# A delta-rule scan with two feed-forward layers: where VectorE forms a quad's factors, and ScalarE their roots

**Profile.** One profiled execution on the slowest core, in us unless ns is written; L12 is line 12 of the kernel. 1 busy time (PEld: TensorE's weight loads), 2 busy tenths in 40 slices (PEclk: granted clock), 3 DMA queues, 4 the chain that ended last, 5 costly groups with the idle time before them and its releaser, 6 DMA issues.

```text
span 1100.6 us, 24169 instructions
## 1 busy us (share of the span) xinstructions
PE 1053.8 (96%) x9418; PEld 884.0 (80%) x9418; DVE 665.8 (60%) x1124; ACT 591.8 (54%) x1160; POOL 470.5 (43%) x739
## 2 busy tenths in 40 slices
PE   9688978998999999999999999999999999999998
PEld 6477867988978888888888888888888888888887
DVE  5974676334469888788878879754343433333332
ACT  3644443444579787877777778553333333333322
POOL 5284804784059878777877788300000000000000
PEclk9898888999999999999999999999999999999999
DMA  9968787576522010100101012140101001010000
GB/s 216 205 126 197 165 176 159 104 186 170 133 58 73 15 58 1 58 1 1 59 1 58 1 58 67 34 129 1 58 1 38 21 1 58 1 58 1 4 26 29
DMA packets 177810, 77.17 MB, mean 70 GB/s; under 512 B 139456, under 2 KB 165184, under 8 KB 176576
## 3 DMA queue, kind: packets, MB, share of 16 engines
q1 hardware_dynamic: 167712, 70.90, 26.0%
q10 hardware_dynamic: 9984, 4.72, 1.7%
HBM read 54.63 MB, written 20.71 MB: 68 GB/s over the span
## 4 chain that ended last, share of the span: by engine, by line
PE 79%; DVE 9%; POOL 4%; issue 3%; DMA 2%; ACT 2%; SPq 1%; ACTq 0%; DVEq 0%; POOLq 0%
PE ps L1183 11%; PE ps L1185 11%; PE ps L1184 11%; PE ps L1169 11%; PE ps L1170 11%; PE ps L1171 11%; PE ps L593 2%; PE ps L575 2%; PE ps L568 2%; PE ps L524 2%; DVE scan_x L899 2%; POOL shared L460 2%; POOL scan_x L453 2%; DVE shared L906 1%; PE ps L551 1%
## 5 line engine op out<-in xcount | busy, mean ns | idle before, releaser
L1169 PE MATMUL ps<-x_split,weights 128*128 128x512 f32 x576 | 224.9, 390 | 2.7 <-DVE g_lo L1330 2.2
L1183 PE MATMUL ps<-g_hi,weights 128*128 128x512 f32 x576 | 224.1, 389 | 0.1
L1170 PE MATMUL ps<-x_split,weights 128*128 128x512 f32 x576 | 224.2, 389 | 0.0
L1171 PE MATMUL ps<-x_split,weights 128*128 128x512 f32 x576 | 224.1, 389 | 0.0
L1184 PE MATMUL ps<-g_lo,weights 128*128 128x512 f32 x576 | 224.1, 389 | 0.0
L1185 PE MATMUL ps<-g_hi,weights 128*128 128x512 f32 x576 | 224.1, 389 | 0.0
L1340 DVE TENSOR_TENSOR common<-common 128x512 f32<-128x512 f32 x96 | 66.3, 691 | 135.4 <-ACT common L1242 133.8
L1248 ACT ACTIVATE g_hi<-common 128x512 fp32r<-128x512 f32 x96 | 60.7, 633 | 140.6 <-PE ps L1185 136.2
L1169 PEld LDWEIGHTS ps<-x_split,weights 128*128 128x128 f32 x576 | 108.1, 188 | 26.4 <-DVE g_lo L1330 3.3
L1411 POOL TENSOR_TENSOR common<-common,g_hi 128x512 f32<-128x512 f32 x96 | 124.4, 1295 | 9.1 <-DVE g_hi L1318 9.1
L1404 POOL TENSOR_TENSOR common<-common 128x512 f32<-128x512 f32 x96 | 124.5, 1297 | 8.1 <-POOL common L1397 0.2
(11 more groups left out here) (117 smaller groups left out, 1893.5 us busy)
## 6 DMA issues: line engine op xcount, KB each, us to landing
scan_late<-kq_in SPq DMA_DIRECT2D x10, 896.0 KB, 7.3
shared<-w_in SPq DMA_DIRECT2D x32, 192.0 KB, 2.6
shared<-w_out SPq DMA_DIRECT2D x32, 192.0 KB, 3.2
scan_late<-q_in SPq DMA_DIRECT2D x12, 448.0 KB, 4.6
x_first<-y_t ACTq DMA_DIRECT2D x48, 96.0 KB, 3.2
shared<-x_first SPq DMA_DIRECT2D x6, 768.0 KB, 5.8
x_second<-shared SPq DMA_DIRECT2D x6, 768.0 KB, 4.2
shared<-x_second SPq DMA_DIRECT2D x6, 768.0 KB, 5.8
```

The lines of the kernel that those rows point to most:

```text
L1169: pe.matmul(bank(n), lo, x_hi[:, slot, k, :], start=(k == 0), stop=False)
L1170: pe.matmul(bank(n), hi, x_lo[:, slot, k, :], start=False, stop=False)
L1171: mm = pe.matmul(bank(n), hi, x_hi[:, slot, k, :], start=False, stop=(k == KT - 1))
L1183: pe.matmul(ps_y[m], lo, g_hi[:, d, :], start=(f == 0), stop=False)
```

**Timings so far.**

- median of 3 runs: 1103.64 us (1098.03 to 1106.06)
- the profiled execution: 1102.34 us, span 1100.6 us
- mean granted TensorE clock: 0.978 of full
- TensorE busy: 1053.8 us (96%)
- VectorE busy: 665.8 us (60%)
- ScalarE busy: 591.8 us (54%)
- GpSimd busy: 470.5 us (43%)

**Reference program.**

```python
k_n = k / (np.linalg.norm(k, axis=-1, keepdims=True) + 1e-06)
for t in range(S):                       # S = 768, state is (B, H, 48, 48), starts at 0
    kt, vt, bt = (k_n[:, :, t], v[:, :, t], beta[:, :, t, None])
    y[:, :, t] = np.einsum('bhd,bhde->bhe', q[:, :, t], state)
    v_old = np.einsum('bhde,bhd->bhe', state, kt)
    state = state + bt[:, :, :, None] * np.einsum('bhd,bhe->bhde', kt, vt - v_old)
x = y.transpose(0, 2, 1, 3).reshape(3072, 384)
# first layer, d_ff = 2048
h = x @ w_in
g = (a[0] + a[1] * h + a[2] * h * h + a[3] * h ** 3) / (1.0 + abs(b[0]) * abs(h) + abs(b[1]) * h * h + 1e-06)
x = g @ w_out
# second layer, d_ff = 2048
out = np.maximum(x @ w_in2, 0.0) ** 2 @ w_out2
```

**Modification.** The eight operations of `scales` are no longer split over two steps: all stand in step `scales_step`, ahead of the inversion's six operations instead of behind them. ScalarE's `roots` moves within its step, from behind the cross copy and n to ahead of the cross copy. `scale_v` of quad 2 moves from step 4 to step 5. GpSimd's round 1 no longer waits for the turned inverse of round 0. SyncE stores n of a quad ahead of round 1's inverse where both fall in one step, and stores round 2's inverse in step 15 instead of 13, which also moves the first load of it, `load_inverse(4)`, from step 13 to 15.

```diff
--- before.py
+++ after.py
@@ -63,7 +63,7 @@
     LOADS = 16 * (SUB + 3)
     INV_OPS = 2 * BL - 2
     INV_RING = 3
-    INV_OUT = (None, 6, 13, 23, 28, 36)
+    INV_OUT = (None, 6, 15, 23, 28, 36)
     DVE_ROUND, DVE_STEPS, DVE_OPS = 3, range(12, 22), 6
     POOL_ROUNDS = tuple(r for r in range(1, ROUNDS) if r != DVE_ROUND)
     V_BY_DVE = tuple(range(1, QUADS))
@@ -391,14 +391,14 @@
                 for h in range(6, QUADS):
                     if n == {6: 4, 7: 5, 8: 7}.get(h, 4 * h - 26):
                         load_kq(h)
-                if n == INV_OUT[1] - 1:
-                    store_inverse(1)
                 for h in range(9, QUADS):
                     if n == 4 * h - 26:
                         load_k(h)
                 for h in range(4, QUADS):
                     if n == step_of_quad(h):
                         store_n(h)
+                if n == INV_OUT[1] - 1:
+                    store_inverse(1)
                 for r in range(2, ROUNDS):
                     if n == INV_OUT[r]:
                         store_inverse(r)
@@ -488,8 +488,6 @@
             write_lower(0)
             for r in range(1, ROUNDS):
                 write_lower(r)
-                if r == 1:
-                    pool.wait_ge(inverse_turned, 1)
                 if r in POOL_ROUNDS:
                     invert(r)
             ff.gpsimd(pool)
@@ -788,6 +786,9 @@
                 if n >= 2:
                     take_y(n - 2)
                     take_state(n - 2)
+                for h in range(5, QUADS):
+                    if n == scales_step(h):
+                        roots(norm_chunk(h))
                 if n in X_SPLITS:
                     ff.split_x_hi(act, X_SPLITS.index(n), 0)
                 if n < GROUPS:
@@ -800,11 +801,8 @@
                 if n >= 3 and n % 2 == 1:
                     store_y((n - 3) // 2)
                 for h in range(5, QUADS):
-                    at = square_step(h)
-                    if n == at:
+                    if n == square_step(h):
                         squares(h)
-                    if n == at + 1:
-                        roots(norm_chunk(h))
                 if n == 4 * QUADS - 24:
                     act.preload_act_table_set("natural_log_exp_and_others")
                 if n in W_SPLITS:
@@ -822,34 +820,32 @@
                 dve.wait_ge(sq_ready, h + 1)
                 dve.tensor_reduce(sq_sum[:, QP * h:QP * h + QP], squares_of(h), AX.X, ALU.add).then_inc(sum_ready, 1)
 
-            def scales(c, parts=(0, 1)):
+            def scales(c):
 
                 first, last = NORM_CHUNKS[c][0], NORM_CHUNKS[c][-1]
                 mine = slice(QP * first, QP * last + QP)
                 cols = QP * (last + 1 - first)
                 work = [norm_work[:, i, 0:cols] for i in range(5)]
                 step = NORM * c
-                if 0 in parts:
-                    dve.wait_ge(root_ready, c + 1)
-                    dve.tensor_tensor(work[0], root[:, mine], limits[:, 0:1].to_broadcast([P, cols]),
-                                      ALU.max).then_inc(norm_step, 1)
-                    dve.wait_ge(norm_step, step + 1)
-                    dve.reciprocal(work[1], work[0]).then_inc(norm_step, 1)
-                    dve.wait_ge(norm_step, step + 2)
-                    dve.tensor_tensor(work[2], work[1], sq_sum[:, mine], ALU.mult).then_inc(norm_step, 1)
-                    dve.wait_ge(norm_step, step + 3)
-                    dve.tensor_tensor(work[3], work[2], work[0], ALU.add).then_inc(norm_step, 1)
-                if 1 in parts:
-                    dve.wait_ge(norm_step, step + 4)
-                    dve.scalar_tensor_tensor(out=norm[:, mine], in0=work[3], scalar=0.5,
-                                             in1=limits[:, 1:2].to_broadcast([P, cols]), op0=ALU.mult,
-                                             op1=ALU.add).then_inc(norm_step, 1)
-                    dve.wait_ge(norm_step, step + 5)
-                    dve.reciprocal(work[1], norm[:, mine]).then_inc(norm_step, 1)
-                    dve.wait_ge(norm_step, step + 6)
-                    dve.tensor_tensor(work[4], work[1], beta[:, mine], ALU.mult).then_inc(norm_step, 1)
-                    dve.wait_ge(norm_step, step + 7)
-                    dve.tensor_tensor(key_beta[:, mine], work[4], work[1], ALU.mult).then_inc(scale_ready, 1)
+                dve.wait_ge(root_ready, c + 1)
+                dve.tensor_tensor(work[0], root[:, mine], limits[:, 0:1].to_broadcast([P, cols]),
+                                  ALU.max).then_inc(norm_step, 1)
+                dve.wait_ge(norm_step, step + 1)
+                dve.reciprocal(work[1], work[0]).then_inc(norm_step, 1)
+                dve.wait_ge(norm_step, step + 2)
+                dve.tensor_tensor(work[2], work[1], sq_sum[:, mine], ALU.mult).then_inc(norm_step, 1)
+                dve.wait_ge(norm_step, step + 3)
+                dve.tensor_tensor(work[3], work[2], work[0], ALU.add).then_inc(norm_step, 1)
+                dve.wait_ge(norm_step, step + 4)
+                dve.scalar_tensor_tensor(out=norm[:, mine], in0=work[3], scalar=0.5,
+                                         in1=limits[:, 1:2].to_broadcast([P, cols]), op0=ALU.mult,
+                                         op1=ALU.add).then_inc(norm_step, 1)
+                dve.wait_ge(norm_step, step + 5)
+                dve.reciprocal(work[1], norm[:, mine]).then_inc(norm_step, 1)
+                dve.wait_ge(norm_step, step + 6)
+                dve.tensor_tensor(work[4], work[1], beta[:, mine], ALU.mult).then_inc(norm_step, 1)
+                dve.wait_ge(norm_step, step + 7)
+                dve.tensor_tensor(key_beta[:, mine], work[4], work[1], ALU.mult).then_inc(scale_ready, 1)
 
             def scale_v(h):
                 dve.wait_ge(v_loaded[h % (RING // 4)], 16 * (h // (RING // 4)) + 16)
@@ -964,9 +960,6 @@
             for s in range(2, SUB):
                 place_groups(PLACES[2], s)
             for n in range(LAST_MM):
-                for h in range(4, QUADS):
-                    if n == scales_step(h) + 1:
-                        scales(norm_chunk(h), (1,))
                 if mid_group(n) is not None:
                     take_first_n(mid_group(n))
                     take_products(mid_group(n))
@@ -978,17 +971,17 @@
                     scale_z(n)
                 if n < UPFRONT:
                     mask_products(n)
+                for h in range(4, QUADS):
+                    if n == scales_step(h):
+                        scales(norm_chunk(h))
                 if n in DVE_STEPS:
                     first = 2 + DVE_OPS * DVE_STEPS.index(n)
                     invert(DVE_ROUND, range(first, min(first + DVE_OPS, INV_OPS)))
-                for h in range(4, QUADS):
-                    if n == scales_step(h):
-                        scales(norm_chunk(h), (0,))
                 for h in range(5, QUADS):
                     if n == square_step(h):
                         sums(h)
                 for h in range(2, QUADS):
-                    if n == (4 if h == 2 else 4 * h - 5):
+                    if n == (5 if h == 2 else 4 * h - 5):
                         scale_v(h)
                 if n == min(W_SPLITS):
                     ff.coef_bounds(dve)
```

**Effect.** The kernel now needs 0.58% more time.

The kernel after takes 1107.37 us (median of 20 runs, 1102.32 to 1111.31), the kernel before 1101.74 us (20 runs, 1094.93 to 1106.06): ratio 1.0058, 95% interval 1.0039 to 1.0077. It is slower by 0.6%. The forecast was 1090 us.

What follows compares the result with a forecast made beforehand. The prediction took the scan loop of TensorE, ScalarE and VectorE as the bound, lengthened by n's waits for factors, 24.8 us; half of the 27 us bound, 13.5 us, all passing to the end, gave 1090 us, range 1080 to 1102.

Steps and rivals of the forecast that it cites:

- upper bound of 27: Eight factor steps of the scan loop: at most 3.4 us returned a quad, 27 us over eight.
- step 14: The scan step shown as example: 8.65 us from z to z against 4.34 plain, n waiting for eight factor operations.
- The floor worked out for such a step: VectorE in a factor step: 4.35 us from z on plus about 0.9 for q and masked product, about 5.2 us.
- half of the bound: Scan loop: 13.5 us taken as gain, less coming back where GpSimd or the first steps' extra work lengthens VectorE's part.
- ScalarE no longer waits.: ScalarE's n in the scan: factors stand a step ahead, so its waits, 24.8 us in sum, go.
- All of it passes on to the end: Scan to end: the whole 13.5 us reaches the end, since the feed-forward part starts on the scan's last groups.
- the strongest way to a slower end: Third round's inverse lands after step 16 begins, roots delay ScalarE: three or four us at a few quads, 1116 us.
- this wait stay as it was: Last inversion round: it moves along with the steps before it, and TensorE's 2.0 us wait for it stays.
- Removing GpSimd's wait for round 0: GpSimd's second round starts without waiting for the first inversion, and may slow VectorE there by a microsecond.

**Why the prediction was wrong.**

The prediction was that forming a quad's factors a step ahead takes away ScalarE's waits for them, returns 13.5 us of an upper bound of 27, and passes all of that on to the end: 1090 us against 1103.64. Measured were 1107.37 us against 1101.74, ratio 1.0058 (1.0039 to 1.0077). Two steps of it failed: the later store of an inverse was left out of the sum as a mere risk and is the slowdown, and the gain did not pass on to the end. (Times below are from the traces; z of a step is the start of VectorE's `scale_z` in it, and a step lasts from the z before to its own.)

The main cause of the slowdown is a part of the change that isn't about factors: the second round's inverse is stored in step 15 instead of 13. It then stands in SyncE's queue behind six stores of n, whose issuing held the queue from 135.72 to 144.28 us, and a load of v. The inverse was ready at 136.45 us and its store started at 144.86, where it had started at 136.80 before; TensorE waited 9.6 us before step 16, a step of 16.55 us instead of 4.94. With the store back in step 13 and all else of the change kept, the kernel took 1102.28 us, ratio 1.0000 (0.9981 to 1.0019); the kernel before with this one edit took 1106.53 us, ratio 1.0032 (1.0003 to 1.0061).

1. *Where the path is long, and why.* The prediction read that n's wait for the factors lengthens eight steps, and took step 14 for all of them. The waits stood in eight, but the gain came in half of them: four factor steps fell, from 8.50 to 6.28 us (step 5), 8.76 to 5.63 (14), 9.11 to 5.56 (18) and 10.05 to 6.05 (22), and four did not, steps 1, 3, 7 and 10 (5.46 to 5.42, 6.73 to 6.96, 5.51 to 7.04, 6.73 to 6.92). The floor worked out for such a step, 5.2 us, is a little under what was measured in the four. With the store in step 13 and the roots left where they had been, z of step 23 came 10.8 us ahead of the kernel before, and with the roots in front 5.6 us. So the term "half of the bound", 13.5 us, was near in the better of the two, by another way than the one given: at z of step 12 none of the six kernels with the new place of the factors was more than 0.7 us ahead of the kernel before, and the lead came from steps 14, 18 and 22.

2. *"ScalarE no longer waits."* Wrong in size. 13.4 us in 7 waits remain of 24.8 us in 8, as the factors are formed at the end of one step and n stands at the start of the next. The waits in steps 14, 18 and 22 fell from 13.2 to 3.5 us, the five before only from 11.6 to 9.9. One reason that VectorE's eight operations are slow in some steps is GpSimd: see the last section.

3. *"All of it passes on to the end."* This is the step at which the gain was lost. The first group of step 24 needs the inverse of round 3, which VectorE makes up to step 21. From its last operation the path is store, load, matmul, and it doesn't get shorter when the factor step 22 does. Before the change that inverse was there in time: it was ready at 186.4 us, 12.8 us ahead of z of step 23. In the kernel after it was ready at 193.7, 5.6 us ahead of it, as step 22 was 4.0 us shorter, the loop already 5.2 us late at step 21, and the eight factor operations of step 21 now stand ahead of the inversion's last six (ready 5.3 us after z of step 21 instead of 3.2). TensorE waited 3.1 us for it, and step 24 took 9.01 us instead of 4.34. With the second round's store put right and the roots left in place, of 10.8 us at z of step 23 only 2.2 were left at z of step 24, and TensorE waited 6.5 us for that inverse. With it stored two steps earlier and made one step earlier the wait was nearly gone (step 24 5.82 us), and the kernel took 1096.71 us, ratio 0.9944 (0.9920 to 0.9967). So the factors' new place and the shorter path of that inverse are worth about 6 us together, under half of what was forecast for the first alone. What the factors' place is worth in it is not shown, since the kernel before with round 3's inverse made and stored earlier was not run; it had no wait for that inverse in step 24, of 4.34 us.

4. *The late store as a risk.* The prediction named this mechanism as the strongest way to a slower end, called it the third round's inverse (round 2, counted from 0) landing after step 16 begins, and priced it at three or four microseconds at each of a few quads with 1116 us as the end; a chance of 0.08 was given to slower by over 1%. The mechanism was the one that happened, once, with a price of 11.6 us in its step. To leave it out of the sum is the step that failed first, and the trace of the kernel before had what it takes to work it out: there the queue spends 8.61 us on issuing the ninth quad's four block stores and 1.02 us on the two cross stores, and from the start of the inverse's store to the last issue of its load there are another 4.5 us (136.80 to 141.3), then the landing; the distance to the use in step 16 fell from three steps to one.

5. *What moved between the slack and the end.* In the profiles the kernel after is 8.86 us late at z of step 16 and 0.73 us at step 40. The shorter factor steps 18 and 22 took back 7.6 us of it, step 24 cost 4.7, and step 40 gave 3.6, because the kernel before had waited there 2.0 us for round 5's inverse (a step of 7.95 us) and the late kernel had not. The prediction had this wait stay as it was; it went in the kernel after and in the one with the store back in step 13. So single traces differ by 1.7 us of span where the medians differ by 5.6; the profiled executions lie at 1104.11 us against a median of 1107.37 and at 1102.34 against 1101.74. The 20 runs measure the size, the traces only name the places.

6. *Removing GpSimd's wait for round 0.* It was taken to cost VectorE up to a microsecond and cost nothing: VectorE's turn of the first inverse starts at 47.09 us, 47.12 before. GpSimd's round 1 ended at about 85.3 us instead of 86.9. Its inverse was stored later all the same, at 89.00 us instead of 86.94, since n's stores of a quad now stand ahead of it; TensorE waited for it in neither kernel.

What stays open: whether roots ahead of the cross copy costs anything. ScalarE waits 2.62 us for the sums in step 13 with roots in front, and step 13 is 1.0 us longer, but the kernels with roots in front and behind took 1102.28 and 1099.24 us, ratios 1.0000 (0.9981 to 1.0019) and 0.9986 (0.9966 to 1.0006), which don't exclude each other.

**What to carry to other kernels.**

A queue that issues in order is part of the path: when an issue moves by two steps, look at what now stands ahead of it, what that waits for and how long its issuing takes, not at the two steps. Before a gain is passed on to the end, list the results that come back by another way (here store, load, matmul of each round's inverse), and for each ask how long before its use it is ready; a gain made behind the point at which that work ends shortens its slack and can't be kept beyond it. And when a change has several parts, price each by itself: here one constant cost 4 to 6 us, and with it put back the rest of the change, ratio 1.0000 (0.9981 to 1.0019), gained nothing clear of the noise until a second inverse's path was shortened too.

**What the runs showed of the hardware.**

**VectorE beside GpSimd.** The same eight factor operations of 128x16 elements took 3.01 us (115.46 to 118.47) in the kernel before while GpSimd ran an inversion, and 1.77 us (137.91 to 139.68) when GpSimd had ended its round. Four of the eight are longer (0.62, 0.37, 0.56 and 0.37 against 0.17 us), all of them with two tensor operands from SBUF (in the first and third of them one of the two is a broadcast constant); the two reciprocals, with one, take 0.25 in both, and the other two are the same as well. VectorE's timeline of before:

```profile
115.46 0.62 DVE L834 TENSOR_TENSOR scan_x<-scan_common 128x16 f32<-128x16 f32 x1
116.11 0.25 DVE L837 RECIPROCAL scan_x<-scan_x 128x16 f32<-128x16 f32 x1
...
137.91 0.17 DVE L834 TENSOR_TENSOR scan_x<-scan_common 128x16 f32<-128x16 f32 x1
138.11 0.25 DVE L837 RECIPROCAL scan_x<-scan_x 128x16 f32<-128x16 f32 x1
```

The Trainium skill, page "SBUF — State Buffer", section "SBUF: two separate sides", says that a VectorE operation with two SBUF inputs and a GpSimd operation that reads SBUF take a shared pair of ports in turn, whole instructions at a time. This trace agrees: GpSimd's operations at that time take 0.61 to 0.81 us, and VectorE's short ones grow by up to 0.45 us. Even the two that kept 0.17 us in spite of two such operands fit, as they start at 116.81 and 118.30, just ahead of GpSimd's next operations at 116.82 and 118.32. The prediction had taken the 1.7 us of step 13, beside no inversion of GpSimd, as the measure for every quad.

**The same store at different lengths.** The 512 KB store of round 2's inverse took 2.6 us ahead of n's stores, and behind them 7.06 us in the kernel after, 4.05 with the store moved to step 14, and 4.75 in the kernel before with the store moved to step 15. What it takes behind them differs from run to run by 3 us.

**TensorE waits for its own instructions.** Idle times of 1 us and more of TensorE that wait for nothing the profile names numbered 3 in the trace of before (5.6 us in all between 50 and 312 us), 4 after (7.2 us), and 8 with the store in step 13 (16.8 us). With seven operations a step and both inverses' stores early there were 5 (8.5 us). Here is one of them in TensorE's timeline of the kernel after, and the line on an instruction queue from the same kernel's page of the profile:

```profile
89.86 0.37 PE L597 MATMUL ps<-scan_common,scan_late 64*64 64x64 f32 x2 [2.26 <-issue]
...
q8 instruction: 75, 1.23, 0.5%
```

The eight traces of this case have 43 such idle times, and they fall at only 13 places of TensorE's program, 124 to 126 matmuls or a multiple of that apart (matmul 1094 of 9418 in the line above, then 1344, 1469 and so on). The queue `q8 instruction` moved 75 packets in 1.23 MB, so 16 KB each, one for every 126 matmuls with their weight loads. Each of the 43 ended 1.28 to 1.68 us after one of these packets had landed; the one above, which began at 87.60 us, did so 1.3 us after a packet of 87.34 to 88.53. So TensorE stood waiting for instructions; what makes a packet late was not tried. The granted clock falls with it: in the kernel with the store in step 13 it was 0.52 from 151.2 to 154.1 us, behind 2.65 us idle, and that step 16 took 8.44 us.

This is a further reason why a shorter factor step didn't pass on. In step 6 all six kernels with the new place of the factors have such an idle time, of 1.4 to 2.5 us, and neither of the two without it does; in the kernel after step 6 took 8.91 us instead of 5.97, which is more than step 5 had gained.
